# Last keys' parts stacked in one product, row factors stored element by element, phi's positive part summed on GpSimd

### Which function is being tuned?

```python
def _attn_ref(q, k, v, M_prev, z_prev, beta):
    scores = scale * np.matmul(q, k.transpose(0, 1, 3, 2))
    scores = np.where(causal, -1000000000.0, scores)
    scores = scores - scores.max(-1, keepdims=True)
    a = np.exp(scores)
    a /= a.sum(-1, keepdims=True) + 1e-09
    local = np.matmul(a, v)
    def phi(x):
        return np.where(x > 0, x, np.exp(x) - 1.0) + 1.0
    q_p = phi(q)
    mem_ret = np.einsum('bhsd,bhde->bhse', q_p, M_prev)
    mem_norm = np.einsum('bhsd,bhd->bhs', q_p, z_prev)[..., None] + 1e-06
    mem_out = mem_ret / mem_norm
    g = 1.0 / (1.0 + np.exp(-beta))[None, :, None, None]
    return (g * mem_out + (1 - g) * local).astype(np.float32)

x = attention output as (2304, 512)
x = elu(x @ moe_w_in) @ moe_w_out
x = (g * clip(g + 3, 0, 6) / 6) @ moe2_w_out, with g = x @ moe2_w_in
```

### What does the change do?

Three things change.

1. The last 64 keys. Before, the high and low parts of their probabilities were two products with v's last block, whose lower 64 partitions held zeros (`pt_hi` and `pt_lo`, each with 128 partitions of which 64 were zero). After, GpSimd copies the last 64 columns of probabilities beside themselves (`copy_end`), so that their transpose stands in both halves of the partitions; the host lays the last 64 rows of v twice. ScalarE rounds both halves, VectorE overwrites the lower half of `pt_hi` with the low part, and one product per head is left.
2. The row factors `r_nat` (128 x 9) are written to DRAM straight from their layout, with a DMA whose elements are 4 bytes each, in place of a transpose on TensorE, a rounding copy on ScalarE and a DMA of 9 rows. The chunk `R` leaves the ring of PSUM banks.
3. phi(q) is relu(q) + exp(-relu(-q)). Before, ScalarE wrote relu(-q), relu(q) and the exponential, and GpSimd added the last two. After, GpSimd computes relu(q) as q + relu(-q) (`phi_line`), and ScalarE's exponential of relu(-q), which overwrites its input, waits for that.

```diff
--- before.py
+++ after.py
@@ -33,14 +33,14 @@
 NAT = 2 * QT * P + 2 * P
 
 
-G, C00, C01, C10, C11, C2, R, C3, PHI, TAIL = range(10)
-
-Q0 = 10
-RING = (G, Q0, C00, C01, C10, R, C11, C2, C3, PHI, TAIL)
-
-
-LAST_BANKS = {C00: 5, C01: 0, C10: 1, C11: 2, C2: 3, C3: 4, R: 3, PHI: 5, TAIL: 2}
-LAST_BEFORE = {C00: G, C3: Q0, R: C2, PHI: C00, TAIL: C11, Q0: C3}
+G, C00, C01, C10, C11, C2, C3, PHI, TAIL = range(9)
+
+Q0 = 9
+RING = (G, Q0, C00, C01, C10, C11, C2, C3, PHI, TAIL)
+
+
+LAST_BANKS = {C00: 4, C01: 0, C10: 1, C11: 2, C2: 3, C3: 5, PHI: 4, TAIL: 2}
+LAST_BEFORE = {C00: G, C3: Q0, PHI: C00, TAIL: C11, Q0: C3}
 
 CHUNK = 512
 TAIL_CHUNK = TOKENS % CHUNK
@@ -134,7 +134,6 @@
     phi_t_hi = sb("phi_t_hi", [S], F32R)
     phi_t_lo = sb("phi_t_lo", [S], F32R)
     r_rows = sb("r_rows", [2, S])
-    r_turned = sb("r_turned", [P])
     ident = sb("ident", [P])
     fill = sb("fill", [P])
     ident_b = sb("ident_b", [P], BF16)
@@ -194,7 +193,7 @@
     nat_loaded = [semaphore(f"nat_loaded{i}") for i in range(2)]
     beta_loaded = semaphore("beta_loaded")
     cleared = semaphore("cleared")
-    zeros_ready = semaphore("zeros_ready")
+    end_twice = semaphore("end_twice")
     masks_step = semaphore("masks_step")
     masks_bits = semaphore("masks_bits")
     masks_ready = semaphore("masks_ready")
@@ -296,8 +295,8 @@
             def spread_r(p):
                 if p >= 2:
                     sp.wait_ge(r_loaded[p % 2], 64 * (p // 2))
-                sp.wait_ge(rounded[R], p + 1)
-                sp.dma_start(r_dram[p % 2], r_turned[0:2 * FULL + 1, :]).then_inc(r_sent, 16)
+                sp.wait_ge(r_ready, p + 1)
+                sp.dma_start(r_dram[p % 2].rearrange("i q -> q i"), r_nat[:, p % 2, 0:2 * FULL + 1], allow_slow_non_contiguous=True).then_inc(r_sent, 16)
                 sp.wait_ge(r_sent, 16 * (p + 1))
                 if p >= 2:
                     sp.wait_ge(x_stored, p - 1)
@@ -404,6 +403,8 @@
                 pool.wait_ge(inv_done, p + 1)
                 if p == 0:
                     pool.wait_ge(gate_step, 9)
+                if p >= 2:
+                    pool.wait_ge(r_sent, 16 * (p - 1))
                 for a in range(2):
                     r = inv[:, u, 0:2 * FULL].rearrange("p (i a) -> p a i", a=2)[:, a]
                     rest = rest_by[:, m, 0:FULL, a]
@@ -413,23 +414,36 @@
                 pool.wait_ge(f_step, 2 * p + 1)
                 pool.tensor_tensor(f_nat[:, u, :], f_nat[:, u, :], ratio_by[:, m].rearrange("p i a -> p (i a)"), ALU.mult).then_inc(f_step, 1)
 
+            def copy_end(p):
+                u = p % 2
+                pool.wait_ge(exp_done[LAST], p + 1)
+                pool.tensor_copy(prob[:, u, P_ALL - REST:P_ALL], prob[:, u, P_ALL - 2 * REST:P_ALL - REST]).then_inc(end_twice, 1)
+
             def scale_phi(p):
                 u = p % 2
                 pool.wait_ge(f_step, 2 * p + 2)
                 ph = phi[:, u].rearrange("p t (a d) -> p (t a) d", a=2)
                 pool.tensor_tensor(ph, ph, f_nat[:, u, :].rearrange("p (x o) -> p x o", o=1).to_broadcast([P, 2 * QT, D]), ALU.mult).then_inc(phi_scaled, 1)
 
+            def phi_line(p):
+                u = p % 2
+                pool.wait_ge(q_negated, p + 1)
+                if p >= 2:
+                    pool.wait_ge(turned[TAIL], p - 1)
+                q = nat[:, u, QT * P:2 * QT * P].rearrange("p (t c) -> p t c", t=QT)
+                pool.tensor_tensor(phi[:, u], q, phi_exp[:, :, :], ALU.add).then_inc(phi_line_done, 1)
+
             def phi_sum(p):
                 u = p % 2
                 pool.wait_ge(phi_line_done, p + 1)
                 pool.wait_ge(phi_exp_done, p + 1)
                 pool.tensor_tensor(phi[:, u], phi[:, u], phi_exp[:, :, :], ALU.add).then_inc(phi_done, 1)
 
-            pool.memset(prob[:, :, P_ALL - D:P_ALL], 0.0).then_inc(zeros_ready, 1)
             pool.wait_ge(first_loaded, 16)
             pool.tensor_scalar(qk[:, 0, EDGE:QCOLS], qk[:, 0, EDGE:QCOLS], -0.125, 1.0, ALU.mult, ALU.mult).then_inc(first_scaled, 1)
             pool.wait_ge(qk_loaded[0], 16)
             pool.tensor_scalar(qk[:, 0, 0:EDGE], qk[:, 0, 0:EDGE], -0.125, 1.0, ALU.mult, ALU.mult).then_inc(q_scaled, 1)
+            phi_line(0)
             for g in range(1, PAIRS + 2):
                 if is_pair(g - 1) and g >= 2:
                     scale_q(g - 1)
@@ -449,6 +463,10 @@
                     round_vm(g - 1)
                 if is_pair(g - 2):
                     low_vm(g - 2)
+                    copy_end(g - 2)
+                if is_pair(g - 1) and g >= 2:
+                    phi_line(g - 1)
+                if is_pair(g - 2):
                     factors(g - 2)
 
             scale_phi(PAIRS - 1)
@@ -498,8 +516,6 @@
                 before, q = RING[at], p if at >= 0 else p - 1
                 if before == Q0 and q >= 1:
                     pe.wait_ge(q0_summed, q)
-                elif before == R and q >= 0:
-                    pe.wait_ge(rounded[R], q + 1)
                 elif before != Q0 and q >= 0:
                     pe.wait_ge(low_done[before], q + 1)
 
@@ -525,11 +541,9 @@
                             o = at + P * ((FULL - t) * a + i - t)
                             mm = pe.transpose(ps[:, o:o + P], rows_of(u, i, a)[:, P * t:P * t + P], ident[:, :])
                     if c == C3:
+                        pe.wait_ge(end_twice, p + 1)
                         pad = prob[:, u, P_AT[LAST] + EDGE:P_AT[LAST] + KEYS]
                         mm = pe.transpose(ps[:, at + 2 * P:at + 3 * P], pad, ident[:, :])
-                elif c == R:
-                    pe.wait_ge(r_ready, p + 1)
-                    mm = pe.transpose(ps[0:2 * FULL + 1, at:at + P], r_nat[:, u, 0:2 * FULL + 1], ident[:, :])
                 elif c == PHI:
                     pe.wait_ge(phi_scaled, p + 1)
                     for i in range(FULL):
@@ -556,7 +570,7 @@
                 if t < LAST:
                     pe.wait_ge(low_done[(C11, C2, C3)[t - 1]], p + 1)
                 for a in range(2):
-                    for part, pt in enumerate((pt_hi, pt_lo)):
+                    for part, pt in enumerate((pt_hi, pt_lo)[0:1 if t == LAST else 2]):
                         mm = pe.matmul(ps[:, x_at(a) + P * t - P:x_at(a) + S - P], v_tile(u, a, t), blocks(pt, a, t, P * t, S), start=False, stop=False)
                 mm.then_inc(pv_done[t], 1)
 
@@ -639,7 +653,6 @@
                     scores(g - 1, 2)
                 if is_pair(g - 2):
                     first_values(g - 2, 0)
-                    turn(g - 2, R)
                     first_values(g - 2, 1)
                     turn(g - 2, C11)
                     turn(g - 2, C2)
@@ -670,7 +683,6 @@
             turn(last, C3)
             first_values(last, 1)
             times_v(last, 1)
-            turn(last, R)
             turn(last, PHI)
             times_v(last, 2)
             turn(last, TAIL)
@@ -687,7 +699,7 @@
 
             for n in range(KF):
                 if n == 1:
-                    pe.wait_ge(rounded[R], PAIRS)
+                    pe.wait_ge(low_done[C2], PAIRS)
                 if EARLY <= n + 2 < KF:
                     hidden(0, n + 2, 0)
                 output(0, n, 0)
@@ -728,8 +740,6 @@
             def exp_last(p):
                 u, at = p % 2, last_at(QT * p)
                 act.wait_ge(max_done[LAST], p + 1)
-                if p == 0:
-                    act.wait_ge(zeros_ready, 1)
                 if p >= 2:
                     act.wait_ge(turned[C3], p - 1)
                 act.activation(rows_of(u, LAST, 0), ps[:, at:at + S], ACT.Exp, bias=neg_max[:, u, 2 * LAST:2 * LAST + 1], scale=-1.0,
@@ -756,11 +766,6 @@
             def round_chunk(p, c):
                 at = ring_at(p, c)
                 act.wait_ge(turned[c], p + 1)
-                if c == R:
-                    if p >= 1:
-                        act.wait_ge(r_sent, 16 * p)
-                    act.activation(r_turned[0:2 * FULL + 1, :], ps[0:2 * FULL + 1, at:at + P], ACT.Copy).then_inc(rounded[R], 1)
-                    return
                 if c == G:
                     if p >= 1:
                         act.wait_ge(pv_done[LAST], p)
@@ -790,15 +795,8 @@
                 q = nat[:, u, QT * P:2 * QT * P].rearrange("p (t c) -> p t c", t=QT)
                 act.activation(phi_exp[:, :, :], q, ACT.Relu, scale=-1.0).then_inc(q_negated, 1)
 
-            def positive_q(p):
-                u = p % 2
-                if p >= 2:
-                    act.wait_ge(turned[TAIL], p - 1)
-                q = nat[:, u, QT * P:2 * QT * P].rearrange("p (t c) -> p t c", t=QT)
-                act.activation(phi[:, u], q, ACT.Relu).then_inc(phi_line_done, 1)
-
             def exp_q(p):
-                act.wait_ge(q_negated, p + 1)
+                act.wait_ge(phi_line_done, p + 1)
                 act.activation(phi_exp[:, :, :], phi_exp[:, :, :], ACT.Exp, scale=-1.0).then_inc(phi_exp_done, 1)
 
             def x_round(c, phase):
@@ -853,7 +851,6 @@
```

(11 more changed lines are left out.)

### What does the profiler show before the change?

One profiled execution on the slowest core, in us unless ns is written; L12 is line 12 of the kernel. 1 busy time (PEld: TensorE's weight loads), 2 busy tenths in 40 slices (PEclk: granted clock), 3 DMA queues, 4 the chain that ended last, 5 costly groups with the idle time before them and its releaser, 6 DMA issues.

```text
span 1029.1 us, 13986 instructions
## 1 busy us (share of the span) xinstructions
PE 1010.4 (98%) x5216; PEld 820.4 (80%) x5216; DVE 629.6 (61%) x1170; ACT 320.3 (31%) x744; POOL 169.9 (17%) x240
## 2 busy tenths in 40 slices
PE   5999999999999999999999999999999999999998
PEld 3776667778888888888998888888888888888897
DVE  4888888888664444443445566755655655565565
ACT  5999999994322011211212233001000100100000
POOL 5577877770000000000000000000000000000000
PEclk8999999999999999999999999999999999999999
DMA  5443344312330000000000132000000100100010
GB/s 185 125 154 127 133 147 141 117 55 65 111 99 4 1 1 1 0 0 0 1 1 1 62 103 82 21 1 15 27 0 0 41 0 0 41 0 0 0 42 21
DMA packets 22161, 49.49 MB, mean 48 GB/s; under 512 B 5200, under 2 KB 5344, under 8 KB 22112
## 3 DMA queue, kind: packets, MB, share of 16 engines
q1 hardware_dynamic: 21968, 48.84, 14.5%
q10 hardware_dynamic: 144, 0.00, 0.0%
HBM read 44.04 MB, written 4.79 MB: 47 GB/s over the span
## 4 chain that ended last, share of the span: by engine, by line
PE 86%; ACT 7%; DVE 5%; issue 1%; DMA 0%; POOL 0%; DVEq 0%; ACTq 0%
PE ps L595 38%; PE ps L609 19%; PE ps L617 19%; ACT prob L743 3%; PE ps L481 3%; DVE x_all L1048 2%; PE ps L520 2%; PE ps L551 1%; ACT x_low L749 1%; PE ps L526 1%; DVE pt_lo L1015 1%; DVE neg_max L1001 1%; PE ps L484 1%; ACT phi_exp L791 1%; DVE x_all L1055 1%
## 5 line engine op out<-in xcount | busy, mean ns | idle before, releaser
L595 PE MATMUL ps<-x_hi,w 128*128 128x512 f32 (+1 forms) x1280 | 362.8, 368 | 0.0
L595 PEld LDWEIGHTS ps<-x_hi,w 128*128 128x128 f32 x1280 | 232.8, 189 | 40.9
L595 PE MATMUL ps<-x_lo,w 128*128 128x512 f32 (+1 forms) x640 | 235.4, 368 | 0.0
L609 PE MATMUL ps<-h_hi,w 128*128 128x512 f32 (+1 forms) x640 | 181.2, 368 | 0.0
L617 PE MATMUL ps<-w,h_hi 128*128 128x512 f32 x576 | 177.8, 390 | 0.0
L595 PEld LDWEIGHTS ps<-x_lo,w 128*128 128x128 f32 x640 | 120.6, 188 | 20.1
L609 PEld LDWEIGHTS ps<-h_hi,w 128*128 128x128 f32 x640 | 116.0, 189 | 19.9
L1092 DVE CAST h_hi<-act_tmp 128x512 fp32r<-128x512 f32 (+1 forms) x160 | 64.0, 400 | 110.5 <-PE ps L609 58.6
L838 ACT ACTIVATE act_tmp<-ps 128x512 f32<-128x512 f32 (+1 forms) x80 | 44.4, 555 | 275.7 <-PE ps L595 275.6
L617 PEld LDWEIGHTS ps<-w,h_hi 128*128 128x128 f32 x576 | 107.2, 188 | 21.6
L609 PE MATMUL ps<-h_lo,w 128*128 128x512 f32 (+1 forms) x320 | 117.7, 368 | 0.0
(11 more groups left out here) (122 smaller groups left out, 1164.8 us busy)
## 6 DMA issues: line engine op xcount, KB each, us to landing
nat<-nat_in SPq DMA_DIRECT2D x16, 768.0 KB, 4.4
qk<-qk_t SPq DMA_DIRECT2D x15, 608.0 KB, 4.1
stage<-w_in SPq DMA_DIRECT2D x32, 256.0 KB, 2.7
stage<-w_out SPq DMA_DIRECT2D x32, 256.0 KB, 3.0
out<-rows_out SPq DMA_DIRECT2D x18, 256.0 KB, 2.1
r_rows<-r_dram SPq DMA_DIRECT2D x32, 128.0 KB, 2.7
r_rows<-r_dram SPq DMA_DIRECT2D x32, 16.0 KB, 2.7
qk<-qk_t SPq DMA_DIRECT2D x1, 352.0 KB, 5.0
```

Source lines behind the costliest of these rows:

```text
L595: mm = pe.matmul(ps[:, bank:bank + width], w[:, n, wp, 0, cols], xp[:, m, 0:width], start=(m == 0 and part == 0), stop=(m == KM - 1 and pa ...
L609: mm = pe.matmul(ps[:, Y_AT + 512 * m:Y_AT + 512 * m + width], w[:, n, wp, 1, cols], hp[:, n % 2, 0:width], start=(n == 0 and part == 0), ...
```

### How fast was the old version?

| what | value |
| --- | --- |
| time, median of 3 | 1031.43 us (1031.26 to 1031.65) |
| the profiled execution | 1030.87 us, span 1029.1 us |
| PE busy | 1010.4 us (98%), 5216 instructions |
| PEld busy | 820.4 us (80%) |
| DVE busy | 629.6 us (61%), 1170 instructions |
| ACT busy | 320.3 us (31%), 744 instructions |
| POOL busy | 169.9 us (17%), 240 instructions |
| chain that ended last | PE 86%, ACT 7%, DVE 5%, issue 1% |
| granted TensorE clock, mean | 0.997 |

### Did it help?

The edit cost 6.3% of the run time.

The changed kernel takes 1096.78 us (median of 4, 1092.11 to 1099.65) against 1031.46 us, a ratio of 1.063 (95% interval 1.059 to 1.067): slower by 65 us, far outside the predicted 1043 to 1060. Nearly all of it is lost among the attention pairs: GpSimd's release of the last pair comes at 280.5 us, where it came at 215.7.

A forecast was written before the change was run, and what follows sets the result against it. GpSimd was taken to close the 14.2 us attention loop: 2.4 us later less 0.9 back, net +1.5 (nearer +1.9 without weight rounding); 14 x 1.6 = 22 us, less about 1, giving 1052.5 us, range 1043 to 1060.

The forecast's parts named there:

- The scattered write of the factors: Row factors' write to DRAM: starts earlier than the transposed one did, and was given no cost.
- The wait of ScalarE for GpSimd's sum: Attention pairs: ScalarE's exponential of q waits for GpSimd's sum, from release at 132.43 us until 137.1 us.
- 2.4 us a pair: Attention pairs: ScalarE's exponential of the last rows begins at 137.75 us instead of 135.38, 2.4 us later.
- 0.20 of waiting: Attention pairs, behind the last rows' exponential: 0.20 us of waiting for the last chunk comes back.
- the 0.9 us a pair that was to come back: Attention loop: factors' wait and rounding (0.33 + 0.17), 0.20 waiting for the last chunk, 0.22 of matmuls return.
- the two matmuls of 64 columns: TensorE in the attention pairs: two matmuls fewer, about 0.11 us each, 0.22 us given back per pair.
- the factors' transpose and rounding: TensorE loses one transpose; ScalarE's wait for and rounding of the factors give the loop back 0.33 + 0.17 us.
- The relu pass removed from ScalarE: ScalarE in the attention pairs: one 0.74 us pass over q is taken off; no help if something else closes the loop.
- The strongest other way of the prediction: GpSimd's sum comes in time, ScalarE's relief shortens pairs by about 0.6 us, ending near 1022 us; chance of faster 0.06.

### Why was the prediction wrong?

The direction was right; the size, 21 us of loss forecast against 65 measured, was not. One of the two costly waits was found and well priced; the cost of the write and the fall of the clock were missing.

- **The main cause: two separate slowdowns, each worth 50 us or more alone.** With the element-by-element write alone the kernel took 1084.7 us (+54), with GpSimd's new sum (the positive part of phi(q)) alone 1081.1 us (+50), with both and the stacked product 1096.8 us (+65). They do not add up, since both lengthen one loop of the pairs: in the changed kernel one pair of 21.3 us went by way of the late load, and the next, of 19.4 us, by way of the sum.
- **"The scattered write of the factors starts earlier than the transposed one did and I give it nothing."** This step failed outright. The write puts the 128 factors of a row 4 bytes apart into 512 bytes of DRAM, and its nine rows into 4.5 KB. The DMA engines are through with it in about 1 us, but it counts as done only 8.4 to 9.95 us after its issue with nothing beside it, and up to 15.5 us in the loop. The engine that issues the DMAs waits for it, so the load of the next q and k is issued late; and the load of the next q and v, issued just before the write, is reported after up to 12.5 us (median 7.6) instead of 4.4. With the same 1152 elements 64 bytes apart the kernel took 1028.7 us, with them 4 bytes apart 1094.7 (both with the factors' rows loaded from elsewhere); with four columns of nine by elements 1079.3; as 128 pieces of 36 bytes into the same 4.5 KB 1027.9. So neither the number of elements nor the place costs by itself, but many separate elements close together. That they settle one behind the other is a guess that these times allow; no trace shows it.
- **The wait of ScalarE for GpSimd's sum was found, and placed right.** 4.67 us from the release to the exponential of q were forecast, 4.58 measured. With the sum alone and TensorE's clock held up the kernel took 1061.3 us, 15.93 us a pair, 30 us of loss. By the forecast's own terms this kernel should lose 2.4 us a pair less 0.20 of waiting, about 31 us over 14 pairs. The rest of the 0.9 us a pair that was to come back was put too high: the two matmuls of 64 columns (0.22) gave nothing (1082.7 us with the sum and the stacked product, 1081.1 with the sum alone), and the factors' transpose and rounding (0.5) gave 0.2 us a pair where they were left out without the sum.
- **The clock was left out.** The sum of durations took TensorE's rows at the pace of before, and the idle time that the new wait makes changes that pace: behind 1.66 us without matmuls the granted clock fell from 1.00 to 0.50 (1.2 GHz) for over 3 us, and the slow matmuls stood on the same loop. Most pairs took 17.4 us instead of 15.9. Seven useless matmuls in the gap brought the kernel from 1081.1 to 1061.3 us. The changed kernel and the one with the write alone both have a mean granted clock of 0.85 among the pairs (100 to 180 and 100 to 240 us), so part of the write's 54 us is clock too; how much was not measured.
- **What was said to be taken off.** The relu pass removed from ScalarE (0.74 us) is worth nothing, as it stood in time before a wait for VectorE: with the sum moved to where GpSimd was idle, the kernel took 1032.3 us against 1031.2. The strongest other way of the prediction, a gain of 0.6 us a pair if the sum came in time, was wrong for that reason in the main: with the sum early and the factors turned by VectorE, the whole change took 1031.4 us. The transpose and rounding of the factors are worth 3 us: 1027.9 us without them and with a harmless write. The two matmuls of 64 columns are worth nothing (1030.8 us with the stacked product alone).

### What carries over to other kernels?

A pass moved to an idle engine must be put where its inputs are ready and ahead of that engine's next long wait; its place, not its length, decided between 1081 and 1032 us. When a change opens an idle gap on TensorE in a loop it closes, add the matmuls behind the gap at the lower clock, not only the gap. Do not write a tensor to DRAM as single 4-byte elements side by side: turn it on chip first (1028.2 us with VectorE's transpose). Spreading the elements made the write harmless too, but no run read such spread factors back. And read a DMA's cost from when the next load lands rather than from its bytes or its engines' busy time.
